# Expert order taken from early counts, first expert tiles placed beside the last chunk's routing, two row buffers

**Profile.** The page is one execution under the profiler, slowest core; times in us unless marked ns, Lnnn a source line. Parts: engine busy times, 40 slices in busy tenths (PEclk is TensorE's granted clock), DMA queues, the critical chain, the costliest instruction groups (busy, mean ns, idle before and its releaser), DMA issues.

```text
span 1229.6 us, 19614 instructions
## 1 busy us (share of the span) xinstructions
PE 1123.5 (91%) x5971; PEld 986.8 (80%) x5972; DVE 604.7 (49%) x1221; ACT 317.7 (26%) x720; POOL 326.3 (27%) x240
## 2 busy tenths in 40 slices
PE   7897799999999999999905999999999999999992
PEld 6786799999999999999804887878787878888782
DVE  6878335344352442534288454544444535454445
ACT  6777213143331332423331011010202020200300
POOL 0022495212012120100473014140506060602314
PEclk9999899999999999999956999999999999999997
DMA  7975436213012030101163024241515151312428
GB/s 195 249 207 157 148 103 203 98 52 104 1 59 98 26 112 1 52 18 52 52 223 110 34 85 137 64 158 46 176 34 176 45 171 51 120 51 78 153 61 298
DMA packets 100049, 130.83 MB, mean 106 GB/s; under 512 B 25456, under 2 KB 57600, under 8 KB 100000
## 3 DMA queue, kind: packets, MB, share of 16 engines
q1 hardware_dynamic: 80576, 77.49, 20.2%
q10 hardware_dynamic: 13600, 33.76, 8.3%
q0 software_dynamic: 5824, 18.95, 4.6%
HBM read 86.66 MB, written 43.52 MB: 106 GB/s over the span
## 4 chain that ended last, share of the span: by engine, by line
PE 83%; DVE 7%; DMA 5%; SPq 2%; issue 2%; ACT 1%; POOL 0%; DVEq 0%; ACTq 0%; POOLq 0%
PE bank L671 24%; PE bank L840 19%; PE bank L816 16%; PE bank L703 12%; DMA x_row<-routed_rows 3%; PE bank L853 3%; DVE tab L1345 2%; PE bank L827 2%; PE bank L619 1%; PE bank L644 1%; PE bank L752 1%; PE bank L629 1%; PE bank L742 1%; DVE mx L1143 1%; DVE token_rows_a L1447 1%
## 5 line engine op out<-in xcount | busy, mean ns | idle before, releaser
L671 PE MATMUL bank<-x_parts,mlp_weights 128*128 128x384 f32 x1704 | 314.2, 340 | 7.2 <-POOL mlp_weights L488 6.9
L671 PEld LDWEIGHTS bank<-x_parts,mlp_weights 128*128 128x128 f32 x1704 | 298.4, 189 | 13.1 <-issue 8.3
L816 PE MATMUL bank<-expert_parts,xT_high 128*128 (+1 forms) x688 | 218.6, 399 | 19.1 <-DVE xT_low L1395 18.8
L840 PE MATMUL bank<-expert_parts,hT_high 128*128 x688 | 218.8, 400 | 1.4 <-DVE hT_low L1406 1.4
L816 PEld LDWEIGHTS bank<-expert_parts,xT_high 128*128 128x128 f32 x688 | 127.2, 190 | 45.6 <-DVE xT_low L1395 19.2
L703 PE MATMUL bank<-mlp_weights,hidden_parts 128*128 128x512 f32 x648 | 160.4, 392 | 0.0
L566 POOL TENSOR_TENSOR expert_parts<-raw_expert_a,expert_parts 128x1024 fp32r<-128x1024 f32 x32 | 76.0, 2395 | 314.9 <-ACT expert_parts L1064 314.9
L840 PEld LDWEIGHTS bank<-expert_parts,hT_high 128*128 128x128 f32 x688 | 126.9, 189 | 27.0 <-issue 1.7
L703 PEld LDWEIGHTS bank<-mlp_weights,hidden_parts 128*128 128x128 f32 x648 | 120.7, 188 | 21.3
L816 PE MATMUL bank<-expert_parts,xT_low 128*128 (+1 forms) x344 | 136.2, 396 | 0.0
L840 PE MATMUL bank<-expert_parts,hT_low 128*128 x344 | 135.1, 393 | 0.0
(11 more groups left out here) (171 smaller groups left out, 1277.5 us busy)
## 6 DMA issues: line engine op xcount, KB each, us to landing
raw_expert_b<-in_w ACTq DMA_DIRECT2D x32, 512.0 KB, 3.7
raw_expert_a<-in_w ACTq DMA_DIRECT2D x32, 512.0 KB, 3.9
x_row<-routed_rows SPq DMA_DIRECT2D x43, 256.0 KB, 2.6
expert_rows<-y_row SPq DMA_DIRECT2D x43, 256.0 KB, 2.1
expert_rows<-zeros SPq DMA_DIRECT2D x4, 2304.0 KB, 12.6
v_sb<-in_v SPq DMA_DIRECT2D x32, 256.0 KB, 4.2
k_sb<-in_kT SPq DMA_DIRECT2D x16, 288.0 KB, 3.8
qbd<-in_qT SPq DMA_DIRECT2D x32, 144.0 KB, 3.5
```

Of the source, the lines that this page charges most:

```text
L671: last = nc.tensor.matmul(bank[:, 0:CHUNK], w_sb[:, i, wp, at:at + P], xp[:, par, part, k, :], start=n == 0, stop=n == 3 * KB - 1)
L816: last = nc.tensor.matmul(ps[half][:, 0:512], (xTh, xTl)[xp][:, k, :], ew_sb[:, bass.ds(slot, 1), wp, k * F2 + half * 512:k * F2 + half * ...
L840: last = nc.tensor.matmul(ps[5][:, 0:D], (hTh, hTl)[hp][:, f, :], ew_sb[:, bass.ds(slot, 1), 2 + wp, f * D:(f + 1) * D].rearrange("p a n - ...
```

**Timings so far.**

| | before |
|---|---|
| median of three timed runs | 1234.02 us |
| profiled execution, its own time | 1231.2 us |
| its span | 1229.6 us |
| TensorE matmul busy | 1123.5 us (91%) |
| VectorE busy | 604.7 us (49%) |
| ScalarE busy | 317.7 us (26%) |
| GpSimd busy | 326.3 us (27%) |
| TensorE busy, 615 to 630 us | 0.26 of 15 us |
| TensorE busy, 630 to 655 us | 2.27 of 25 us, granted clock 0.50 |
| TensorE busy, 655 to 670 us | 9.22 of 15 us, granted clock 0.73 |
| TensorE busy, 670 to 680 us | 10.00 of 10 us, granted clock 0.96 |

**Computes.**

```python
# q, k, v: (4, 8, 576, 64); 2304 tokens of 512; MLP of 1536; 8 experts of 512 x 1024 x 512; all f32
x = windowed_causal_attention(q, k, v)          # window 64, rows softmaxed
xn = x / sqrt(mean(x * x) + 1e-6) * rms_g
x = (silu(xn @ w_gate) * (xn @ w_val)) @ w_out
noisy = x @ gate + log1p(exp(x @ w_noise)) * noise      # (2304, 8)
top2 = the two largest of noisy in each row
w = softmax of those two
for e in range(8):
    for k in range(2):
        rows = top2[:, k] == e
        out[rows] += w[rows, k] * (relu(x[rows] @ w1[e]) @ w2[e])
```

**Change tried.** At block 7 of the last chunk TensorE sums the counts of the first five chunks, and VectorE makes from them an order of the experts: the fullest one first, then the others in turn, cyclically. The table's constants go by that order. The first expert's weights are loaded, rounded and split from block 8 of the last chunk on, at a place read from the order; GpSimd splits them in halves of 512 columns instead of pieces of 1024. The first three tiles belong to the first expert and their rows are known before the last chunk is routed, so they need neither its scatter nor the table: their matmuls stand between the steps of the last chunk's routing. The table is computed with columns over partitions and turned by two small matmuls, and the computation of the gather places is put off to tiles 3 and 4. `x_row` has two buffers, and its loads are issued one tile earlier against the stores. Besides, SyncE's attention items 6 to 15 are written out instead of looped, and the first four blocks of MLP weights are loaded after items 7, 9, 12 and 14 (before: the first two after item 5, the next two after the last item).

```diff
+    x_row = moe.take("x_row", [P, 2, D], F32)
...
             load_chunk(sp, 0)
-            for i in range(EARLY_BLOCKS):
-                load_block(sp, i)
-            with sp.Fori(PAIRS // 2 + 1, LOOPS - 1) as m:
-                sync_item(sp, 2 * m, 0)
-                sync_item(sp, 2 * m + 1, 1)
...
+            for n in range(PAIRS + 2, ITEMS):
+                sync_item(sp, n, n % 2)
+                if n in (7, 9, 12, 14):
+                    load_block(sp, (7, 9, 12, 14).index(n))
...
-            sp.wait_ge(scattered, 16 * ONE + 96 * CHUNKS)
...
+            sp.wait_ge(order_ready, 1)
+            sp.wait_ge(v_done, FB * (CHUNKS - 1))
+            sp.wait_ge(scattered, 16 * ONE + 96 * (CHUNKS - 1))
+            for t in range(FIRST_TILES):
+                load_rows(t, t % 2)
+            sp.wait_ge(ye_zeroed, 16 * (CHUNKS - 1))
             sp.wait_ge(table_done, 1)
-            load_rows(1)
-            with sp.Fori(2, ETILES) as t:
-                load_rows(t)
-                store_rows(t - 2)
+            sp.wait_ge(scattered, 16 * ONE + 96 * CHUNKS)
+            load_rows(3, 1)
+            load_rows(4, 0)
+            store_rows(0)
+            with sp.Fori(0, (ETILES - 5) // 2) as m:
+                for a in range(2):
+                    load_rows(2 * m + (5 + a), (5 + a) % 2)
+                    store_rows(2 * m + (1 + a))
...
-            for q in range(4):
+            for q in range(11):
                 expert_piece_low(0, q)
             scatter(CHUNKS - 1)
-            for q in range(4, 16):
+            for q in range(11, 16):
                 expert_piece_low(0, q)
...
         def pe_experts(pe):
-            pe_xT(pe, 0)
-            pe_up2(pe, 0, 0, 0)
-            pe_xT(pe, 1)
+            c = CHUNKS - 1
+            pe.wait_ge(order_ready, 1)
+            pe_up2(pe, 0, 0, 0, (0,))
+            for t in range(CHUNK_TILES):
+                pe_yT(pe, c, t)
+            pe_up2(pe, 0, 0, 0, (1,))
+            pe_xT(pe, 1, 1, 0)
+            for t in range(CHUNK_TILES):
+                pe_logits(pe, c, t)
+            pe_hT(pe, 0)
+            pe_up2(pe, 1, 0, 0)
+            pe.wait_ge(chosen_done, CHUNKS)
+            pe_count(pe, counted)
+            pe_ranks(pe, c)
+            pe_xT(pe, 2, 0, 1)
+            pe_down2(pe, 0, 0, 0)
+            pe_table_rows(pe)
+            pe_hT(pe, 1)
+            pe_up2(pe, 2, 0, 0)
+            pe_xT(pe, 3, 1, 1)
+            pe_down2(pe, 1, 0, 0)
             pe.wait_ge(table_done, 1)
...
         def act_chunk(act, c, par, first, last):
             for i in range(FB):
                 act_gate(act, c, i)
+                if last and i == 8:
+                    act.wait_ge(order_ready, 1)
+                    act.wait_ge(v_done, FB * c)
+                    act.wait_ge(ye_zeroed, 16 * (CHUNKS - 1))
+                    for q in range(4):
+                        load_expert_piece(act, 0, q)
+                if last and i >= 10:
+                    load_expert_piece(act, 0, 2 * i - 16)
+                if last and i >= 9:
+                    expert_piece_high(act, 0, 2 * i - 18)
+                if last and i >= 10:
+                    load_expert_piece(act, 0, 2 * i - 15)
                 act_h_high(act, c, i)
...
+                if last and i >= 9:
+                    expert_piece_high(act, 0, 2 * i - 17)
...
+        def dve_order(dve):
+            link = Chain(dve, order_chain, 0)
+            iota = rc[:, 0:E]
+            dve.wait_ge(early_counted, 1)
+            link(nc.vector.tensor_copy(early_count[:], BANK_B[:, COUNTS:COUNTS + E]))
+            link(nc.vector.max(out=early_top[:], in_=early_count[:]))
+            link(nc.vector.max_index(out=early_idx[:], in_max=early_top[:], in_values=early_count[:]))
+            link(nc.vector.tensor_copy(star[:], early_idx[:, 0:1]))
+            link(nc.vector.tensor_scalar(e_at[:], iota, star[:, 0:1], None, ALU.add))
...
         def dve_experts(dve):
+            c = CHUNKS - 1
+            dve_xT(dve, 0)
+            dve_relu(dve, 0, (0,))
+            for t in range(CHUNK_TILES):
+                dve_yT(dve, c, t)
+            dve_relu(dve, 0, (1,))
+            dve_xT(dve, 1)
+            dve_logits(dve, c)
+            dve_hT(dve, 0)
+            dve_top2(dve, c)
+            dve_relu(dve, 1)
+            dve_slots(dve, c)
+            dve_xT(dve, 2)
             link = dve_table(dve)
-            dve_xT(dve, 0)
-            dve_places(dve, link)
-            dve_relu(dve, 0)
-            dve_xT(dve, 1)
-            with dve.Fori(1, ETILES - 1) as t:
+            dve_y(dve, 0)
+            dve_table_rows(dve, link)
+            dve_hT(dve, 1)
+            dve_relu(dve, 2)
+            dve_xT(dve, 3)
+            dve_y(dve, 1)
+            for t, extra in ((3, dve_places), (4, dve_combine)):
+                dve_hT(dve, t - 1)
+                dve_relu(dve, t)
+                dve_xT(dve, t + 1)
+                extra(dve, link)
+                dve_y(dve, t - 1)
+            with dve.Fori(5, ETILES - 1) as t:
```

More of the change, by code:

```diff
@@ L149, in attention_moe_kernel @@
     zeros = at("zeros", [P, D], F32, STAGE_OFF)
+    order = Area(sq_pos)
+    early_count = order.take("early_count", [P, E], F32)
+    early_top = order.take("early_top", [P, E], F32)
+    early_idx = order.take("early_idx", [P, E], U32)
+    star = order.take("star", [P, 1], F32)
+    wrap = order.take("wrap", [P, E], F32)
+    e_at = order.take("expert_at", [P, E], F32)
+    base_at = order.take("base_at", [P, E], F32)
+    pick = order.take("pick", [P, E, E], F32)
+    t_p = order.take("tile_of_row", [P, 2], F32)
+    past = order.take("past", [P, E + 1], F32)
+    y_row = order.take("y_row", [P, D], F32)
+    assert order.pos <= sq_end
     moe = Area(keep.pos)
     raw_exp_b = moe.take("raw_expert_b", [P, 2, 1024], F32)
-    x_row = moe.take("x_row", [P, D], F32)
-    y_row = moe.take("y_row", [P, D], F32)
+    x_row = moe.take("x_row", [P, 2, D], F32)
+    assert moe.pos - keep.pos <= KB * CHUNK * 8
     xTh = moe.take("xT_high", [P, KB, P], F32R)
     xTl = moe.take("xT_low", [P, KB, P], F32R)
-    free_late = moe.pos
     relu = moe.take("relu", [P, F2], F32)
@@ L160, in attention_moe_kernel @@
     hTl = moe.take("hT_low", [P, FB2, P], F32R)
+    t_sel = moe.take("t_select", [P, ETILES], F32)
+    picked = moe.take("picked", [P, E, E], F32)
     count = moe.take("count", [P, E], F32)
+    tiles_i = moe.take("tiles_int", [P, E], I32)
     ntile = moe.take("ntile", [P, E], F32)
     tend = moe.take("tend", [P, E], F32)
-    tile_e = moe.take("tile_e", [P, ETILES], F32)
-    tile_b = moe.take("tile_b", [P, ETILES], F32)
-    row_f = moe.take("row_f", [P, ETILES], F32)
+    begin = moe.take("begin", [P, E], F32)
+    row_at = moe.take("row_at", [P, E], F32)
     last_row = moe.take("last_row", [P, E], F32)
+    is_at = moe.take("is_at", [P, E], F32)
+    at_row = moe.take("at_row", [P, 2, E], F32)
+    cols = moe.take("table_columns", [P, 4], F32)
     final = moe.take("final", [P, 2, E], F32)
@@ L175, in attention_moe_kernel @@
     of_e = moe.take("of_e", [P, 2 * TILES, E], F32)
[L177 to L182, removed]
+    assert moe.pos <= sq_pos
     ROWS_A = SLOTB // D
@@ L261, in attention_moe_kernel @@
         table_done = sem("table_done")
+        early_counted = sem("early_counted")
+        order_chain = sem("order_chain")
+        order_ready = sem("order_ready")
+        counted = sem("counted")
+        columns_done = sem("columns_done")
+        rows_done = sem("rows_done")
         xs_zeroed = sem("xs_zeroed")
@@ L293, in attention_moe_kernel @@
         T_STORED = T_END + E
+        T_W = T_STORED + E
+        T_FIRST = T_W + E
+        FIRST_TILES = 3
+        assert T_FIRST + FIRST_TILES <= 160
         def entry(eng, at, top):
@@ L441, in _, with load_rows @@
                              zeros[:].unsqueeze(1).to_broadcast([P, tiles, D])).then_inc(ye_zeroed, 16)
-            sp.wait_ge(scattered, 16 * ONE + 96 * CHUNKS)
[L446 to L454, removed]
+            def load_rows(t, buf):
+                if not (isinstance(t, int) and t < 2):
+                    sp.wait_ge(xT_done, t - 1)
+                row = entry(sp, T_FIRST + t if isinstance(t, int) and t < FIRST_TILES else t + T_ROW, TOP_ROW)
+                sp.dma_start(x_row[:, buf, :], xs_dram[bass.ds(row, P), :]).then_inc(x_row_in[buf], 16)
             def store_rows(t):
@@ L732, in pe_yT @@
             pe.wait_ge(y_ready, n + 1)
-            if bank is not BANK_A:
-                pe.wait_ge(h_done, STEPS)
-            elif t == 0:
+            if bank is BANK_A and t == 0:
                 pe.wait_ge(rms_ready, CHUNKS if isinstance(c, int) and c >= CHUNKS - 2 else c + 2)
@@ L762, in pe_ranks, with pe_count, pe_table_rows @@
                              ).then_inc(rank_done, 1)
+        COUNTS, ROW_A, ROW_B = 96, 112, 160
+        def pe_count(pe, done):
```

(129 more changed lines are left out.)

88 lines of the change are left out of this document (28 added, 60 removed).

**Effect.**

| | before | after |
|---|---|---|
| median of the runs | 1229.67 us (8 runs, 1227.4 to 1235.21) | 1160.42 us (8 runs, 1158.15 to 1161.76) |
| span of the profiled execution | 1229.6 us | 1160.7 us |
| last attention matmul starts | 129.1 us | 124.1 us |
| last matmul of the MLP ends | 609.7 us | 598.0 us |
| last expert matmul ends | 1209.2 us | about 1139.8 us |

By the table, attention gave 5.0 us, the MLP 6.7 and the expert tiles 57.7; the tail behind the last expert matmul is as long as before, 20.4 and 20.9 us.

The account below looks back on a forecast made before the run. TensorE was taken to bound the kernel nearly everywhere, pausing where the change acts. Terms 36 + 4 + 8 + 3 - 3 = 48 us took 1234 to 1186 us, range 1174 to 1204 us.

Parts of the forecast that it names:

- VectorE copies still held up behind GpSimd: Between MLP and expert loop: VectorE copies would still wait on GpSimd's splitting; 7 us of waits left for that.
- The hole between the MLP and the expert loop: From the MLP's last matmul to the expert loop: 36 us of 43.3 us waits gained, 4 us from the clock.
- the way in which the time was to end on the slower side: Transposes and relus beside GpSimd's splitting, two or three held as long as 23.71 us: about 1245 us; slower 0.03.
- Beside the routing: Last chunk's routing: three ups and a down, near 38 us of TensorE work, cover 5 us to counts, 10 to scatter.
- Later row waits: Six later expert tiles: two row buffers and earlier loads take 8 us of the 11.1 us waits for rows.
- MLP weight loads: MLP blocks 2 and 3 loaded before attention ends: 3 us of the 6.9 us wait for split weights.
- Added work: Loads and roundings in the MLP's last blocks, the order chain and the small matmuls: 3 us against the gain.

**Why the prediction was wrong.**

The direction was right, the size was not: 48 us were forecast and 69.25 measured, against 1229.67 us (the first three runs of before had a median of 1234.02, so 1186 us stood 4 us high from the start). Two steps failed above all. The forecast put the earlier loads of MLP weights at 3 us, with attention untouched, and they gave 12.2; and it kept 7 us back for VectorE copies still held up behind GpSimd, while no copy that feeds TensorE was held, so that the waits between the MLP and the expert loop fell by 41.7 us and not by 36. The terms of the sum, one by one:

**The hole between the MLP and the expert loop, forecast 36 + 4 us, measured 46.6.** Before, TensorE waited 5.2 + 13.8 + 18.8 + 5.5 us there, and 0.7 for the last chunk's rows in `y_sb`, 44.0 us in all. After, it waits 2.3. That is 41.7 us; the expert tiles shrank by 57.7 us in all, of which waits explain 52.8 (these 41.7 and the row waits below), so about 4.9 us are left for matmuls that no longer run at the lower clock. The step that failed is the 7 us kept for VectorE copies still held up behind GpSimd. The copies that feed TensorE (split transposes, relus, y rows) read the PSUM banks, and the trace of the kernel before shows them unharmed: while GpSimd splits without a gap from 924.67 us on, they take what they take elsewhere.

```profile
924.67 4.78 POOL L566 TENSOR_TENSOR expert_parts<-raw_expert_a,expert_parts 128x1024 fp32r<-128x1024 f32 x2 [46.48 <-ACT expert_parts L1064]
...
925.50 0.68 DVE L1404 CAST hT_high<-bank 128x512 fp32r<-128x512 f32 x1
...
929.86 0.69 DVE L1416 TENSOR_SCALAR relu<-bank 128x512 f32<-128x512 f32 x1 [1.97 <-PE bank L816]
```

For the same reason the way in which the time was to end on the slower side (held transposes and relus, 1245 us) did not happen. Held were only operations that read and write SBUF alone, and not all of these, and in the kernel after nearly all of those of the routing and of the places fall into gaps of GpSimd's splitting.

**Beside the routing.** The prediction put the gain of the hole down to three ups and a down (the products with `w1` and `w2`) laid beside the routing, and sized them at 38 us: 24 matmuls each, 0.4 us a matmul. That step was wrong too. A matmul takes 0.39 us from its start to its end, but the next one starts about 0.23 us after it, so 24 of them take 5.5 us and the four about 22. The chain of the kernel before has such a group:

```profile
1195.55 5.51 PE bank L840 x24
```

The routing was longer than taken, too: after the change the counts were there 16 us after the MLP's last matmul and the scatter ended 11.5 us later (before 10 and 9.6), where 5 and 10 were given. Up to the table's own matmuls at 622.5 us TensorE had only two ups and a down of these four, about 16.5 us at the full clock; the last chunk's transposes and logits, the transposes of the tiles and a granted clock of 0.89 from 600 to 615 us filled the rest. That the waits left there are only 2.3 us is therefore in part luck. With those tiles put back behind the routing, the kernel took 1174.78 us, 14.4 more than after, and TensorE waited 16.9 us in the hole instead of 2.3. The other 27 us went without them. Two parts of the change bear on these 27: the first rows no longer wait for the last scatter (13.8 us before), and the split of the first weights does not run beside the table. One wait more in the kernel before, which puts GpSimd's splitting behind the table and the places, brought it from 1229.5 to 1209.3 us and the copy from 23.71 to 0.17 us. Without that wait the copy was held until GpSimd had no rounded piece left, since ScalarE, which rounds them, stood in front of its own wait for the table. How the 27 us divide is not shown: the early rows, the early weights, the pieces of 512 columns, the new form of the table and the gather places put off to later tiles were not put back one by one.

**Later row waits, forecast 8 us, measured 11.1.** All of them went. The prediction gave the second buffer and the earlier loads together as the reason; it is the earlier loads alone. Before, the load of a tile stood in SyncE's queue behind the store of the tile three before it, which waits for the end of that tile; after, it stands behind the store of the tile five before, which is two tiles earlier and not one. Before the change a load was therefore issued about 6 us ahead of its use (issued at 938.59 us, its transposes at 944.39, 2.22 us late). With two buffers and that order the kernel took 1171.06 us, with 9.3 us of row waits; with one buffer and the new order 1161.51 us.

**MLP weight loads, forecast 3 us, measured 12.2.** This is the largest miss. The prediction saw only the wait for split weights of blocks 2 and 3, and took half of it. It left out that the same edit moves the loads of blocks 0 and 1 out of attention's way: before, their six transfers (1.5 MB) were issued together in front of attention's loads for items 8 and 9, and TensorE waited 5.0 us for keys soon after, in a stage that the prediction took as untouched. And the two pauses cost more than their waits: up to the end of the MLP the time fell by 11.7 us, TensorE's waits by 7.8. The windows of the kernel before around both (stretch and its length; busy time of TensorE, weight loads, VectorE, ScalarE, GpSimd; granted clock; DMA share, GB/s) show a clock of 0.50 at 60 and at 144 us, the lower of the two levels, 1.2 GHz:

```profile
60.00:64.00 4.00, 2.22 (x11) 2.22 (x11) 0.31 (x1) 0.00 (x0) 0.00 (x0) 0.50 1.17 288
...
140.00:144.00 4.00, 0.42 (x1) 0.45 (x2) 0.00 (x0) 0.00 (x0) 4.00 (x4) 0.72 0.25 94
144.00:148.00 4.00, 4.00 (x14) 4.00 (x14) 0.00 (x0) 0.20 (x1) 3.92 (x4) 0.50 0.66 197
```

With the loads and the loop put back alone, the kernel took 1172.67 us and both waits returned, 4.4 us for keys and 9.4 for split weights. The loop and the places of the loads were put back together, so what writing out the loop does by itself stays open; the waits name the loads.

**Added work, forecast 3 us against, measured below 1.** The loads, roundings and the order chain in the last chunk's blocks show as waits of 0.3 and 0.2 us of TensorE; in 390 us of the MLP (200 to 590 us, before 210 to 600) it is busy 389.5 us, before 389.7.

The terms as measured, 46.6 + 11.1 + 12.2 - 0.5 = 69.4 us, meet the 69.25. The 4.9 us of clock in the first of them is what was left over in the expert tiles, so only the 12.2 us of an own run test this sum.

The main cause of the measured outcome: 44 us of TensorE waits between the MLP and the expert loop fell to 2.3. Of these, 14.6 went because known tiles fill the last chunk's routing, as the run with the tiles behind it shows. The other 27 went with that run as well; the largest part in them is a small VectorE copy of the table that GpSimd's splitting had held for 23.71 us, worth 20.2 us together with the small operations behind it where they alone were freed, and beside it the first rows no longer wait for the last scatter. Two moves of SyncE's loads gave the rest, 12.2 and about 11 us.

**What to carry to other kernels.**

A hole that reads as "nothing to do during the routing" may be mostly a small operation held up by a neighbour: look for the one whose duration is a hundred times that of its twins, see what runs over exactly that stretch, and move that first; one wait may give half of what a reordering gives. In an in-order DMA queue, put a load ahead of any store that waits for the end of a step, before adding a buffer. When an edit touches a queue, cost every stage whose transfers share it, and count a long pause at its wait plus the matmuls behind it at the lower clock. Size a run of matmuls by the distance of their starts, not by the duration of one.

**What the runs showed of the hardware.**

VectorE operations that read a PSUM bank were not held while GpSimd subtracted in SBUF (0.68 and 0.69 us within such a run). Of those whose tensors all lie in SBUF some were held and some were not, and how long differs. The timelines of the kernel before, first in attention, then behind the MLP:

```profile
101.26 0.72 POOL L488 TENSOR_TENSOR mlp_weights<-raw_mlp,mlp_weights 128x256 fp32r<-128x256 f32 x1 [1.33 <-PE bank L619]
101.35 0.18 DVE L1155 RECIPROCAL rs<-rs 128x3 f32<-128x3 f32 x1
101.56 0.84 DVE L1157 TENSOR_TENSOR p_sb<-p_sb,rs 128x384 f32<-128x384 f32 x1
...
628.76 23.71 DVE L1345 CAST tab<-tend 128x8 int32<-128x8 f32 x1
...
654.51 0.16 DVE L1277 COPY mix<-w_now 128x6 f32<-128x6 f32 x1
654.71 2.12 DVE L1353 TENSOR_TENSOR shift<-tend,ntile 128x8 f32<-128x8 f32 x1
656.86 2.33 DVE L1354 TENSOR_SCALAR shift<-shift 128x8 f32<-128x8 f32 x1
...
654.43 4.74 POOL L566 TENSOR_TENSOR expert_parts<-raw_expert_b,expert_parts 128x1024 fp32r<-128x1024 f32 x2 [1.99 <-ACT expert_parts L1064]
```

The reciprocal and the copy into `mix` have one input in SBUF and take what they take elsewhere, though GpSimd subtracts beside them. The product into `p_sb` has two and takes 0.84 us, 0.56 where GpSimd is idle. The two operations on `shift` end with the first and with the second piece of that GpSimd row, each held for one instruction. The copy into the table was held over ten of them, 629.39 to 652.44 us. By the profile it starts 0.63 us before the first of them, in which time a copy of 0.17 us would have ended; starts on GpSimd are rough, and whether the hold begins before the start that is shown stays open. In the MLP the subtraction of the hidden parts takes 0.56 us alone and up to 1.68 us beside GpSimd, about one piece of 512 columns (1.29 us) more.

The Trainium skill, page "SBUF — State Buffer", section "Who interferes with whom", says that VectorE's second port pair is shared with GpSimd under an exclusive lock that is held for the whole instruction, and that a VectorE instruction with at most one SBUF input, outside the two-port modes, does not contend. The same section of the Trainium skill has VectorE instructions with two SBUF inputs contend with a GpSimd instruction that reads SBUF, and lets casts and `tensor_scalar` enter the two-port modes where their operands meet its conditions; which mode an instruction ran in no trace here shows. The trace agrees in who is held: not the operations that read PSUM (0.68 us), nor the reciprocal (0.18 us), but the operations with two inputs in SBUF (0.84 and 2.12 us), the `tensor_scalar` on `shift` (2.33 us) and the cast into the table. In how long, the cast differs: it waited for ten instructions, not for one, so here the measurement decides. Why it was passed over again and again, until GpSimd had no rounded piece left, while the next ones got in between two pieces, stays open; no run here changed that alone.

Scattering by GpSimd did not hold the copy up: in the kernel before with the splitting moved, the copy took 0.17 us while a scatter ran (627.12 to 628.08 us).
